# An attention and two-layer MLP kernel: the half-filled last score tile of a pair as two row tiles, other pairings of row halves, and a later split of layer 1's weights

**Profile.** The page is one execution under the profiler, slowest core; times in us unless marked ns, Lnnn a source line. Parts: engine busy times, 40 slices in busy tenths (PEclk is TensorE's granted clock), DMA queues, the critical chain, the costliest instruction groups (busy, mean ns, idle before and its releaser), DMA issues.

```text
span 1301.6 us, 25695 instructions
## 1 busy us (share of the span) xinstructions
PE 1247.7 (96%) x9808; PEld 1098.7 (84%) x9808; DVE 847.0 (65%) x1615; ACT 631.8 (49%) x1185; POOL 518.6 (40%) x582
## 2 busy tenths in 40 slices
PE   5899999999999979999999999999999999999998
PEld 4777777777777759999999999988999999999997
DVE  2788888888888858877777777896343434343432
ACT  3776767777777635544434444555232323232322
POOL 5676777777777436411111111674111111111110
PEclk9999999999999999999999999999999999999999
DMA  3323222422222113100000000331000000000000
GB/s 91 81 68 107 56 57 59 122 73 58 57 56 56 53 33 98 49 1 1 0 0 0 0 0 0 92 111 41 1 26 1 24 0 24 0 14 10 6 19 25
DMA packets 85915, 51.07 MB, mean 39 GB/s; under 512 B 40512, under 2 KB 75328, under 8 KB 85824
## 3 DMA queue, kind: packets, MB, share of 16 engines
q1 hardware_dynamic: 85824, 49.82, 14.3%
HBM read 45.09 MB, written 4.72 MB: 38 GB/s over the span
## 4 chain that ended last, share of the span: by engine, by line
PE 51%; DVE 7%; POOL 2%; issue 1%; ACT 1%; POOLq 0%; ACTq 0%; DVEq 0%
PE y_ps L871 26%; PE h_ps L848 25%; DVE act_out L1035 3%; POOL arg L825 1%; DVE act_out L1042 1%; DVE act_out L1028 1%; DVE act_out L1050 1%; DVE arg L1017 1%; POOL w_in_late_lo L810 1%; POOL w_out_late_lo L810 0%; ACT act_out L938 0%; ACT g_hi L955 0%; ACT x_hi L992 0%; ACT w_in_late_hi L982 0%; ACT act_out L941 0%
## 5 line engine op out<-in xcount | busy, mean ns | idle before, releaser
L611 DVE TENSOR_SCALAR_CACHE_REDUCE probs<-score_ps 128x1152 f32<-128x1152 f32 x144 | 190.4, 1356 | 52.6 <-PE score_ps L406 52.4
L955 ACT ACTIVATE g_hi<-act_out 128x384 fp32r<-128x384 f32 x192 | 100.9, 525 | 244.3 <-DVE act_out L1050 203.4
L348 POOL TENSOR_SCALAR probs<-probs,exp_inv 128x1152 f32<-128x1152 f32 x144 | 175.6, 1232 | 106.5 <-DVE exp_inv L603 105.9
L1022 DVE TENSOR_SCALAR arg<-h_ps 128x384 f32<-128x384 f32 x96 | 53.5, 558 | 235.8 <-PE h_ps L848 235.8
L848 PE MATMUL h_ps<-x_hi,w_in_late_lo 128*128 128x384 f32 x576 | 193.4, 336 | 0.0
L848 PE MATMUL h_ps<-x_hi,w_in_late_hi 128*128 128x384 f32 x576 | 193.2, 335 | 0.0
L848 PE MATMUL h_ps<-x_lo,w_in_late_hi 128*128 128x384 f32 x576 | 192.9, 335 | 0.0
L566 ACT ACTIVATE probs<-probs,neg_max 128x1152 f32<-128x1152 f32 x144 | 180.6, 1256 | 21.0 <-DVE probs L611 20.9
L825 POOL TENSOR_SCALAR act_out<-act_out 128x384 f32<-128x384 f32 x96 | 51.2, 533 | 342.5 <-ACT act_out L947 342.4
L825 POOL TENSOR_SCALAR arg<-arg 128x384 f32<-128x384 f32 x96 | 63.5, 662 | 260.9 <-DVE arg L1017 260.9
L448 PEld LDWEIGHTS ring_ps<-ident,probs 64*128 64x128 f32 x2592 | 120.5, 140 | 54.4 <-issue 28.3
(11 more groups left out here) (90 smaller groups left out, 2878.1 us busy)
## 6 DMA issues: line engine op xcount, KB each, us to landing
k_raw<-in_k_dram SPq DMA_DIRECT2D x32, 288.0 KB, 4.2
v_raw<-in_v_dram SPq DMA_DIRECT2D x32, 288.0 KB, 3.1
q_raw<-in_q_dram SPq DMA_DIRECT2D x32, 256.0 KB, 3.7
stage<-in_moe_w_in_dram SPq DMA_DIRECT2D x32, 256.0 KB, 2.7
stage<-in_moe_w_out_dram SPq DMA_DIRECT2D x32, 256.0 KB, 2.7
out_dram<-stage SPq DMA_DIRECT2D x12, 192.0 KB, 2.2
out_dram<-stage SPq DMA_DIRECT2D x12, 128.0 KB, 2.3
q_raw<-in_q_dram SPq DMA_DIRECT2D x32, 32.0 KB, 3.6
```

The source lines that it names most:

```text
L348: nc.gpsimd.tensor_scalar(probs[:, r, hd, :], probs[:, r, hd, :], exp_inv[:, r, hd:hd + 1], 1.0, ALU.mult, ALU.mult).then_inc(probs_made, 1)
L611: nc.vector.tensor_scalar(probs[:, r, hd, :], score_ps[:, FROM + hd * S:FROM + (hd + 1) * S], -SCORE_SCALE, None, ALU.mult, ALU.min, accum ...
L955: nc.scalar.activation(g_hi[:, j % HR, :], act_out[:, j % HR, :], ACT.Copy)\
```

**Timings so far.**

| what | value |
|---|---|
| median of 3 runs | 1303.23 us (1301.74 to 1303.45) |
| the profiled execution, its span | 1303.44 us, 1301.6 us |
| PE busy, share of the span | 1247.7 us, 96% |
| DVE, ACT, POOL busy | 847.0, 631.8, 518.6 us |
| first and last start of a score product | 15.9 and 456.4 us |
| the row minimum and drain of a tile (L611) | 144 times, 1.357 us each |
| the chain that ended last: PE in `second` L871 and `first` L848 | 26% and 25% of the span |

**Task.**

```python
# q, k, v: (4, 8, 1152, 64) f32
q_pool = q.reshape(B, H, S // 2, 2, D).mean(axis=3)         # 576 query rows a head
scores = (1 / sqrt(D)) * q_pool @ k^T                       # 576 x 1152
attn = exp(scores - max); attn /= attn.sum() + 1e-9
x = (attn @ v) -> (2304 tokens, 512)
h = x @ w_in;   g = h * cos(h);                     x = g @ w_out     # layer 0, d_ff 2048
h = x @ w_in2;  g = where(h > 0, h, exp(min(h, 0)) - 1);  out = g @ w_out2     # layer 1
```

**Patch.** Three things. (1) Slot 4's scores become two products of 64 rows each (one a head), which add to the same PSUM banks; they lie in banks 2 to 4 and not 0 to 2, each head opens the accumulation of some banks and the other closes it, and they alternate with the transposes of the slot. The tile is drained in two pieces (384 and 768 columns), whose minima a third DVE instruction joins; its exponential moves into slot 0 of the next pair. (2) In slots 0 to 3 the products of the two heads are issued in other pairings, scores start before the last 128 columns (`rest`) are transposed, the first transposes wait for one head's probabilities only, and slot 0 waits for the drain of slot 4 in two steps. The copies are dealt anew: in slots 4 and 0 ACT takes one more of DVE's, and DVE takes the first k copy of each pair. (3) Layer 1's weights are split from two slots ahead of their use (`in`) or in the slot of the same number (`out`), that is mostly in the first block of layer 1, where before they were split in the last block of layer 0.

```diff
-            scores_made = sem("scores_made")
+            scores_made = [sem("scores_made_0"), sem("scores_made_1")]
+            FIRST = [(0, BANK - FROM), (BANK - FROM, 2 * BANK - FROM), (2 * BANK - FROM, S)]
+            SECOND = [(S - end, S - begin) for begin, end in reversed(FIRST)]
+            OPENS = (0, 1, 0)
@@ def by_act(e)
                 if e[0] == "big":
-                    return e[2] == 1 and ((e[1] + LAG) % SLOTS != MIX or e[3] == 0)
-                return e[0] in ("rest", "k", "q")
+                    i = (e[1] + LAG) % SLOTS
+                    if i == MIX or i == 0 and e[2] == 0:
+                        return e[3] == 1
+                    return e[2] == 1
+                return e[0] in ("rest", "q") or e[0] == "k" and e[2] > 0
@@ TensorE
+                def score(p, i, hd, b, w):
+                    of, by = [(q_hi, k_hi), (q_hi, k_lo), (q_lo, k_hi)][w]
+                    rows = slice(hd * HALF, (hd + 1) * HALF)
+                    begin, end = (FIRST if hd == 0 and i != MIX else SECOND)[b]
+                    at = FROM + (0 if hd == 0 and i != MIX else S)
+                    opens, closes = w == 0, w == 2
+                    if i == MIX:
+                        opens, closes = opens and hd == OPENS[b], closes and hd != OPENS[b]
+                    return nc.tensor.matmul(score_ps[:, at + begin:at + end], of[rows, p % 2, i * P:(i + 1) * P],
+                                            by[rows, p % 2, begin:end], start=opens, stop=closes)
+                def scores_begin(p, i):
...
+                    if i == 0 and n:
+                        pe.wait_ge(mix_first_drained, p)
+                    elif n:
+                        pe.wait_ge(scores_drained, PASSED[n - 1])
+                def double_slot(p, i):
...
+                        pe.wait_ge(probs_made, PASSED[n] - heads_of(n) + 1)
                         turn_big(n, 0)
+                    if scored:
+                        scores_begin(p, i)
+                        for w in range(3):
+                            score(p, i, 0, 0, w)
+                            score(p, i, 1, 2, w)
+                        if i == 0 and p:
+                            pe.wait_ge(scores_drained, PASSED[p * SLOTS - 1])
+                        score(p, i, 1, 1, 0)
+                    if turned:
                         turn_rest(n, 0)
+                    if scored:
+                        score(p, i, 0, 2, 0)
                     if turned:
                         turn_rest(n, 1)
...
+                def mix_slot(p):
...
+                        turn_big(n, 0)
+                    if scored:
+                        scores_begin(p, MIX)
+                        score(p, MIX, 1, 1, 0)
+                    if turned:
+                        turn_rest(n, 0)
+                    if scored:
+                        score(p, MIX, 0, 2, 0)
+                        score(p, MIX, 1, 1, 1)
+                        score(p, MIX, 0, 2, 1)
+                    if turned:
+                        turn_rest(n, 1)
+                    if scored:
+                        score(p, MIX, 0, 2, 2).then_inc(mix_left[2], 1)
+                        score(p, MIX, 1, 1, 2).then_inc(mix_left[1], 1)
+                        score(p, MIX, 0, 0, 0)
+                        score(p, MIX, 0, 0, 1)
+                    if turned:
+                        turn_big(n, 1)
+                    if scored:
+                        score(p, MIX, 0, 0, 2).then_inc(mix_left[0], 1)
+                        pe.wait_ge(mix_left[2], p + 1)
+                        score(p, MIX, 1, 2, 0)
+                    for e in prep:
+                        turn_input(e, 0)
+                    if scored:
+                        score(p, MIX, 1, 2, 1)
+                        pe.wait_ge(mix_left[1], p + 1)
+                        score(p, MIX, 0, 1, 0)
+                        score(p, MIX, 1, 2, 2).then_inc(mix_first_made, 1)
+                        score(p, MIX, 0, 1, 1)
+                    for e in prep:
+                        turn_input(e, 1)
+                    if scored:
+                        pe.wait_ge(mix_left[0], p + 1)
+                        score(p, MIX, 1, 0, 0)
+                        score(p, MIX, 0, 1, 2).then_inc(scores_made[0], 1)
+                        score(p, MIX, 1, 0, 1)
+                        score(p, MIX, 1, 0, 2).then_inc(scores_made[1], 1)
@@ VectorE
+                def drain_mix(n):
+                    r, at, border = n % SETS, FROM + S, SECOND[2][0]
...
+                    dve.wait_ge(mix_first_made, n // SLOTS + 1)
+                    nc.vector.tensor_scalar(probs[:, r, 0, border:S], score_ps[:, at + border:at + S], -SCORE_SCALE, None,
+                                            ALU.mult, ALU.min, accum_out=mix_min[:, 0:1]).then_inc(mix_first_drained, 1)
+                    for hd in range(2):
+                        dve.wait_ge(scores_made[hd], n + 1)
+                    nc.vector.tensor_scalar(probs[:, r, 0, 0:border], score_ps[:, at:at + border], -SCORE_SCALE, None,
+                                            ALU.mult, ALU.min, accum_out=mix_min[:, 1:2]).then_inc(scores_drained, 1)
...
+                    nc.vector.tensor_tensor(neg_max[:, r, 0:1], mix_min[:, 0:1], mix_min[:, 1:2], ALU.min)\
+                        .then_inc(mix_max_made, 1)
@@ the MLP
+            AHEAD = 2
@@ def weights_due(layer, t, j)
-                due = [(FT + at - 1, "in")] if 1 <= at <= FT else []
-                return due + ([(FT + at - FLAG - 1, "out")] if FLAG + 1 <= at <= FT + FLAG else [])
+                due = [(at + AHEAD, "in")] if FT <= at + AHEAD < 2 * FT else []
+                return due + ([(at, "out")] if FT <= at < 2 * FT else [])
@@ the sync engine's weight loads
-                for j in range(FT + FLAG):
+                for j in range(FT + 1):
                     if j < FT:
                         load_w(sp, FT + j, "in")
-                    if j >= FLAG:
-                        load_w(sp, FT + j - FLAG, "out")
+                    if j:
+                        load_w(sp, FT + j - 1, "out")
```

More of the change, by code:

```diff
@@ L139, in attention_moe_kernel @@
             exp_inv = sb("exp_inv", [P, SETS, 2])
+            mix_min = sb("mix_min", [P, 2])
             probs_t = sb("probs_t", [P, KT, 2, SQ])
@@ L151, in attention_moe_kernel @@
             split_made = sem("split_made")
-            scores_made = sem("scores_made")
+            scores_made = [sem("scores_made_0"), sem("scores_made_1")]
             shared_bank_left = sem("shared_bank_left")
+            mix_left = [sem(f"mix_left_{b}") for b in range(3)]
+            mix_first_made = sem("mix_first_made")
+            mix_first_drained = sem("mix_first_drained")
+            mix_max_made = sem("mix_max_made")
             rest_half_made = sem("rest_half_made")
@@ L355, in split @@
                     cols = prep_cols(e)
-                    at_least(pool, scores_made, SLOTS * (p - 1))
+                    for hd in range(2):
+                        at_least(pool, scores_made[hd], SLOTS * (p - 1))
                     wait_taken(pool, e)
@@ L386, in _ @@
                 pe.wait_ge(ident_made, 2)
-                def scores(p, i, part):
-                    n = p * SLOTS + i
[L391 to L443, removed]
@@ L445, in turn @@
+                def scores_begin(p, i):
+                    n = p * SLOTS + i
+                    if i == 0:
+                        pe.wait_ge(split_made, prep_number(("q", p, 0, 3)) + 1)
+                    if i == 3:
+                        pe.wait_ge(split_made, prep_number(("q", p, 3, 2)) + 1)
+                    if i == 0 and n:
+                        pe.wait_ge(mix_first_drained, p)
+                    elif n:
+                        pe.wait_ge(scores_drained, PASSED[n - 1])
                 def turn(to, of, half):
@@ L466, in turn_rest @@
                     if half == 0:
+                        pe.wait_ge(probs_made, PASSED[n])
                         wait_bank_free(pe, e)
@@ L512, in weighted @@
                     last.then_inc(bank_filled, 1)
-                def slot(p, i):
+                def double_slot(p, i):
                     n = p * SLOTS + i - LAG
                     prep = [e for e in entries(p, i) if e[0] in ("k", "q")]
-                    turned = 0 <= n < TILES
+                    turned, scored = 0 <= n < TILES, exists(p)
                     if turned:
-                        pe.wait_ge(probs_made, PASSED[n])
+                        pe.wait_ge(probs_made, PASSED[n] - heads_of(n) + 1)
@@ L520, in slot @@
                         turn_big(n, 0)
+                    if scored:
[7 more added lines that the diff above has]
+                    if turned:
                         turn_rest(n, 0)
-                    if exists(p):
-                        scores(p, i, 0)
+                    if scored:
+                        score(p, i, 0, 2, 0)
@@ L524, in slot @@
                     if turned:
```

(114 more changed lines are left out.)

**Outcome.** The edit hardly moved the run time (-0.16%).

The kernel now takes 1301.63 us (median of 12 runs, 1298.98 to 1302.75), before 1303.34 us (12 runs, 1301.62 to 1305.04): a ratio of 0.9984, 95% interval 0.9976 to 0.9991. That is 1.7 us where 16 had been forecast. The profiled execution took 1301.61 us, its span is 1299.8 us.

A forecast was written before the change was run, and what follows sets the result against it. PE was taken to bound the kernel in both places, with DVE not far behind in attention. From 1303.2 us, 11 us off in attention (0.7 us a pair, 16 pairs) and 5 in the MLP gave 1287 us, range 1277 to 1299.

The forecast's parts named there:

- Slots 4 and 0, forecast to win 0.7 us a pair: Attention: transposes between row tiles and less idle, against about 0.3 us extra DVE time, net 0.7 us over 16 pairs.
- the 0.3 that had been put down: Attention: the idle before slot 0 mostly goes, as DVE has one copy fewer there, 0.3 us a pair.
- put down at 0.4 to 0.6: Attention, slot 4: transposes fill in between the row tiles, gaining 0.4 to 0.6 us of 1.53 us.
- Slot 4's normalisation in time for slot 1: Attention: no loss from late normalisation was put in the sum; the forecast said only that it may be late.
- the strongest way to the other side: Attention: slot 0's wait and late normalisation lose 8 us, MLP gains 5: 1306 us; chance of any slower result 0.11.
- the counter-case: Attention: 1.2 us of new waiting a pair against 0.7 gained, giving 1306 us; chance of any slower result 0.11.
- The new pairings of slots 0 to 3 give next to nothing: Attention, slots 0 to 3: issuing the two heads' products in other pairings gains next to nothing.
- That DVE would stand close behind PE: Attention: DVE is not far behind PE, busy 82.39 of 100 us against PE's 96.37.
- The MLP, forecast 5 us: MLP: about 5 us come back by moving the split of layer 1's weights out of layer 0's last block.
- the 5.7 us that had been read from windows that stop at 880 us: MLP, last block of layer 0: 5.7 us lost against the undisturbed rate of products.
- the split fits there: MLP, layer 1: the weight split fits, as DVE is asked for half as many operations a slot; no separate size.

**Why the prediction was wrong.**

The forecast was 1287 us, 11 us won in attention and 5 in the MLP. It came to 1301.6 us. The main cause is in attention: slot 4's tile is normalised too late for slot 1 of the next pair, and PE idles 0.69 us in every pair waiting for it. With the attention part of the change alone the kernel took 1306.3 us, 3.6 us more than the 1302.75 of before; with the whole change and only that wait taken away it took 1289.99 us.

**Slots 4 and 0, forecast to win 0.7 us a pair: right in size, in part by luck.** By the trace they win 0.76 us (10.73 to 9.97), but by two errors that cancel. Slot 4 got 1.56 us shorter (4.89 to 3.33): 0.62 us is the idle before slot 0, twice the 0.3 that had been put down, and the other 0.94 us is what the transposes between the row tiles were to give, put down at 0.4 to 0.6. Slot 0 got 0.75 us longer (3.29 to 4.04), which wasn't in the sum; part of it is that the weight load of its seventh score product waits 0.37 us for the second drain of slot 4's tile.

**Slot 4's normalisation in time for slot 1: this step failed, and it is the main cause.** The forecast had named the late normalisation only as the strongest way to the other side, and left it out of the sum. Slot 4's exponential stands in ACT's program behind a copy that waits for PE, and its sum in DVE's program behind a full drain of 1.35 us, so POOL ends at 219.72 us and PE idles 0.69 us until 219.77, in every pair. With the exponential and the sum moved ahead of these two, the pair fell from 27.73 to 27.00 us and the kernel to 1289.99 us, a ratio of 0.9904 where it had been 0.9984: about 10 us. The forecast gain made a pair of 26.85 us; of the 0.88 us between that and 27.73, this wait is 0.73. The 1.2 us a pair that the counter-case assumed was too much; 0.7 was enough to cancel the gain. The exponential and the sum were moved together. POOL then ended 0.76 us after the start of slot 0's v products in place of 2.80, and 0.7 us of that would have been enough, so one move may have done alone; no run shows it.

**"The new pairings of slots 0 to 3 give next to nothing": near in the net, but again two things that cancel.** With the late normalisation out of the way, slots 1 to 3 together took 17.02 us a pair where the kernel before took 16.83: 0.19 us lost, some 3 us in the kernel. Under it lies a wait of 0.66 us a pair that the forecast didn't see. The last 128 columns are transposed in two halves, the second waiting until the first has left PE. Before, six score products stood between the two; now it is one. PE works in the order of its program, so what stands behind waits too: two groups of products start 0.47 us apart with little between. With the second half three products later, slots 1 to 3 were 0.22 us shorter each, the pair fell to 27.07 us, and the kernel took 1288.98 us, a ratio of 0.9893. The rest of what changed in slots 1 to 3 wins: with both waits gone they took 16.38 us, 0.45 less than before, nearly all of it in slot 2 (6.34 to 5.95); which part of the change does it isn't shown. So this wait is nearly as large as the late normalisation, but a gain that wasn't in the forecast either hid most of it. The Trainium skill, page "TensorE: Matmul & The Clock Gate", section "The mechanism", says that matmuls are never reordered, only weight loads are pulled ahead; the trace agrees, with the waiting transpose and the score product behind it both starting at 221.38 us.

**Both waits together are more than the miss in attention.** With both taken away the pair takes 26.35 us, 1.20 us less than before the change, and the kernel 1279.76 us, a ratio of 0.9821. So the forecast gain of 0.7 us a pair was there, and more, under two waits of 0.73 and 0.66 us, of which each costs 10 to 12 us of the kernel. That DVE would stand close behind PE, as the forecast held, didn't decide anything: it is busy 83% at that pace (248.06 of 300 us).

**The MLP, forecast 5 us: near in size, by two errors that cancelled.** The traces give 3.9 us (825.9 to 821.9). The last block of layer 0 with the border got 10.8 us faster (from the first product of layer 0 to the first of layer 1, 414.1 to 403.3 us), twice the 5.7 us that had been read from windows that stop at 880 us; they left out an idle of 2.50 us at 883.9 to 886.4, and the products at half clock behind it. But 6.9 us (10.8 less 3.9) come back in layer 1: "the split fits there" counted DVE's work and not the order of the queues. A staging buffer is free only when POOL has split the weight in it. POOL ran late behind the first exponential of the layer, and the sync queue issues a load only after the one before it in program order could start; so the load that ACT needed was issued at 891.90 us. ACT waited 4.89 us for it, its copies of y stood behind that, and PE idled 3.87 us. Then PE ran until 903.6 us with its products of 384 columns starting 0.32 us apart where 0.17 is usual, its granted clock 0.92 and 0.95 in the two windows there, that is at 1.2 GHz for part of them. With the copies of y ahead of the weights the idle and the slow clock were gone and the kernel took 1297.47 us, a ratio of 0.9957: 3.5 us less by the ratios, 4.8 us less of MLP in the trace, so half to two thirds of the 6.9 us. What holds back the rest isn't shown.

What stays open: the 2.1 us that attention takes longer in the profiled execution are less than the 15 pairs' 0.18 us each; the start and the end of attention move by some tenths of a microsecond from one kernel to the next, with the clock granted in the first 60 us (0.73 after and 0.95 before in the window from 28 to 60 us), and weren't taken apart. Nor was the rest of slot 0's extra time.

**What to carry to other kernels.**

When work is taken out of the slot of a tight engine, follow the tile whose deadline moves nearer through every engine's program order, and price what stands ahead of it in each queue: here a copy that waited 0.94 us and a drain of 1.35 us cost 0.73 us a pair, as much as slots 4 and 0 had won (0.76). Between two instructions of one in-order engine of which the second waits for the first, leave several independent ones; a busy row hides such a wait, so measure by the period of the loop and not by busy time. And where a loader, a splitter and a drain share a queue, put the drain that the critical engine waits for ahead of work that waits for a transfer.

**What the runs showed of the hardware.**

A DVE operation on 128x384 can take almost three times as long when POOL has begun a subtraction just before it. In the last block of layer 0 of the kernel before, timeline of DVE and POOL:

```profile
867.72 1.30 POOL L810 TENSOR_TENSOR w_in_late_lo<-stage,w_in_late_hi 128x512 fp32r<-128x512 f32 x1 [0.51 <-ACT w_in_late_hi L982]
867.84 1.59 DVE L1035 SCALAR_TENSOR_TENSOR act_out<-arg,act_out 128x384 f32<-128x384 f32 x1
```

and in an earlier block, where POOL runs nothing between 600.73 and 604.24 us:

```profile
601.35 0.56 DVE L1035 SCALAR_TENSOR_TENSOR act_out<-arg,act_out 128x384 f32<-128x384 f32 x1
```

In these places the one that begins first runs at its usual length and the other takes longer: at 820.22 the same line begins 0.04 us ahead of such a subtraction (820.26) and takes 0.56 us, and the subtraction then takes 1.67 us where the one above takes 1.30. In the last block of layer 0 the long ones came on top of the number of operations; no run here took the one away without the other.
